# Routed experts: x ahead of h, four banks for y, and expert weights requested one piece at a time

### Which function is being tuned?

```python
def _attn_ref(q, k, v, g_norm):                     # 8 batches, 8 heads, 576 rows, 64 columns
    kv = np.einsum('bhsd,bhse->bhde', k, v)
    out = np.einsum('bhsd,bhde->bhse', q, kv)
    rms = np.sqrt(np.mean(out * out, axis=-1, keepdims=True) + 1e-06)
    return out / rms * g_norm
# x: (4608, 512)
def _moe_ref(x, w_in, w_out, alpha):                # dense, d_ff 2048
    h = x @ w_in
    g = np.maximum(h, 0.0) + alpha * np.minimum(h, 0.0)
    return g @ w_out
def _moe2_ref(x, w_gate, w_output_gate, w1, w2):    # routed, 8 experts, top 1, F 1024
    logits = x @ w_gate
    e_idx = np.argmax(logits, axis=1)
    probs = softmax(logits)
    gate_w = probs[np.arange(N), e_idx]
    eom = 1.0 / (1.0 + np.exp(-(x @ w_output_gate)))
    for e in range(E):
        mask = e_idx == e
        h = np.maximum(x[mask] @ w1[e], 0.0)
        out[mask] = gate_w[mask, None] * eom[mask, e, None] * (h @ w2[e])
```

### What does the change do?

Four things change together. GpSimd waits before each piece but the first of a half until the piece before it has landed. The y of successive units goes to two banks in turn, that of the last two units to two more, and TensorE starts a y when the one two units earlier has been copied. VectorE turns and splits x before h, and SyncE loads x before it stores h. At the start of the routed part the orders of all engines are changed: TensorE does two ys before the fifth h, and the last tile's metadata is scattered after the second expert's first half. The row numbers of a scatter are copied before the wait for y.

```diff
+        Y_BANKS = [psAcc[0], psO, psY, psH[0]]
-        def load_expert(engine, e, half, n):
+        def load_expert(engine, e, half, n, late=None):
             for ch in range(4):
+                if ch and late is not None:
+                    engine.wait_ge(stage2_in[ch - 1], 16 * late + 16)
+                    engine.sem_inc(pool_passed, 1)
                 load_piece(engine, e, 4 * half + ch, ch, n + ch)
 # SyncE
+            sp.wait_ge(tab_set, 1)
+            load_x(5, 1, 4)
+            load_x(6, 0, 5)
+            fetch_h(3, 3)
             sp.wait_ge(m_sorted, 16 * TG * TILES)
             load_meta(2, 0, 1)
             load_meta(3, 1, 1)
+            store_h(4, 0, 3)
             load_meta(4, 0, 2)
-            fetch_h(3, 3)
-            store_h(4, 0, 3)
-            sp.wait_ge(tab_set, 1)
-            load_x(5, 1, 4)
-            load_x(6, 0, 5)
             fetch_h(4, 0)
             def unit(v, r, n, m):
-                store_h(v + 2, r, v + 1)
                 load_x(v + 4, r, v + 3)
                 load_meta(v + 2, r, n + 1)
+                store_h(v + 2, r, v + 1)
                 fetch_h(v + 2, r)
 # GpSimd
             def scatter(u, of, n, last, m):
-                pool.wait_ge(uy_set, u + 1)
                 unit_meta(pool, u, of, n)
-                if not (isinstance(m, int) and m == 0):
-                    pool.wait_ge(scattered[last], 16 * m)
                 nc.gpsimd.tensor_copy(uid[:, of:of + 1], ...
                 pool.wait_ge(uid_set, u + 1)
+                pool.wait_ge(uy_set, u + 2)
+                if not (isinstance(m, int) and m == 0):
+                    pool.wait_ge(scattered[last], 16 * m)
...
-            for t in range(TILES):
+            for t in range(TILES - 1):
                 sort_rows(t)
+            sort_y(TILES - 1)
             pool.wait_ge(early_set, 4)
-            load_expert(pool, early_expert(pool, SECOND), 0, 8)
+            load_expert(pool, early_expert(pool, SECOND), 0, 8, 0)
+            sort_meta(TILES - 1)
             scatter(0, 0, 0, 1, 0)
-            load_expert(pool, early_expert(pool, SECOND), 1, 12)
+            load_expert(pool, early_expert(pool, SECOND), 1, 12, 1)
             scatter(1, 1, 0, 0, 1)
-            load_expert(pool, early_expert(pool, THIRD), 0, 16)
+            load_expert(pool, early_expert(pool, THIRD), 0, 16, 2)
 # (and in the loop: late = 2 * turn + 1 and 2 * turn + 2)
 # ScalarE
+            act.sem_inc(uy_set, 1)
-                nc.scalar.activation(out_sb[to], psAcc[0][:, :], ACT.Copy,
+                nc.scalar.activation(out_sb[to], Y_BANKS[to][:, :], ACT.Copy,
             uh_high(0, 1, -1)
+            y_high(0, 0, 0)
             uh(3, 0)
             uh(3, 1)
             ux_high(4, 0, 3)
-            y_high(0, 0, 0)
-            uh(4, 0)
+            y_high(1, 1, 0)
             expert_high(0, 0)
             expert_high(0, 1)
-            uh(4, 1)
+            uh(4, 0)
             expert_high(0, 2)
             expert_high(0, 3)
-            y_high(1, 1, 0)
+            uh(4, 1)
             ux_high(5, 1, 4)
+            y_high(2, 0, 1)
             for n in range(4):
                 expert_high(1, n)
-            y_high(2, 0, 1)
 # VectorE (start of the routed part, cut: h_turn(0) before table_turns, uh_low(1, ...) between
 # the parts of the table, x of unit 4 after the whole table, uh_low(2, ...) before expert_low(0, ...))
             def unit(v, r, n, m):
                 x_turn_u(v + 3, 1 - r, m + 1)
+                ux_low(v + 3, 1 - r)
                 h_turn(v + 1)
-                ux_low(v + 3, 1 - r)
 # TensorE
-            def y_unit(u, half, turn=0):
+            def y_unit(u, half, to, turn=0):
-                        mm = pe.matmul(psAcc[0][:, :], uhT[...], W[...],
+                        mm = pe.matmul(Y_BANKS[to][:, :], uhT[...], W[...],
...
-            y_unit(0, 0)
-            y_unit(0, 1)
-            h_unit(4, 0, 0, 3)
-            h_unit(4, 0, 1, 3)
+            y_unit(0, 0, 0)
+            y_unit(0, 1, 0)
+            y_unit(1, 0, 1)
+            y_unit(1, 1, 1)
             (the table's matmuls)
-            y_unit(1, 0)
-            y_unit(1, 1)
-            y_unit(2, 0)
-            y_unit(2, 1)
+            h_unit(4, 0, 0, 3)
+            h_unit(4, 0, 1, 3)
+            y_unit(2, 0, 0)
+            y_unit(2, 1, 0)
...
+            y_unit(done, 0, 2, turn)
+            y_unit(done, 1, 2, turn)
+            pe.wait_ge(uh_set, 2 * done + 3)
+            y_unit(done + 1, 0, 3, turn)
+            y_unit(done + 1, 1, 3, turn)
```

More of the change, by code:

```diff
@@ L668, in sort_rows, with sort_y @@
             def sort_rows(t):
+                sort_y(t)
+                sort_meta(t)
+            def sort_y(t):
                 pool.wait_ge(slot_set, t + 1)
@@ L680, in sort_rows, with sort_meta @@
                                             y_sb[:, m, :], None).then_inc(x_sorted, 16)
+            def sort_meta(t):
                 pool.wait_ge(meta_set, 2 * t + 2)
@@ L721, in unit @@
                     load_expert(pool, pool.value_load(tab[0:1, NEXT, bass.ds(u, 1)], min_val=0, max_val=E - 1),
-                                1, 8 * turn + 12)
+                                1, 8 * turn + 12, 2 * turn + 1)
                 scatter(v, r, n, 1 - r, m)
@@ L727, in unit @@
                     load_expert(pool, pool.value_load(tab[0:1, AFTER, bass.ds(u, 1)], min_val=0, max_val=E - 1),
-                                0, 8 * turn + 16)
+                                0, 8 * turn + 16, 2 * turn + 2)
             over_units(pool, done, unit)
@@ L1391, in _ @@
             ux_low(3, 1)
+            h_turn(0)
             table_turns()
-            h_turn(0)
             expert_low(-1, 2)
@@ L1400, in _ @@
             table_units()
+            uh_low(1, 0)
             table_rest()
+            table_offsets()
+            uh_low(1, 1)
+            table_experts()
             x_turn_u(4, 0, 2)
             ux_low(4, 0)
[L1404 to L1408, removed]
             dve.wait_ge(tab_mm, 1)
@@ L1411, in _ @@
                           ).then_inc(tab_set, 1)
+            h_turn(2)
+            uh_low(2, 0)
+            uh_low(2, 1)
             for n in range(4):
                 expert_low(0, n)
-            uh_low(2, 0)
-            uh_low(2, 1)
             x_turn_u(5, 1, 2)
@@ L1418, in _ @@
             h_turn(3)
+            uh_low(3, 0)
+            uh_low(3, 1)
             for n in range(4):
                 expert_low(1, n)
-            uh_low(3, 0)
-            uh_low(3, 1)
             def unit(v, r, n, m):
@@ L1680, in y_unit @@
                     for hp, wp in PARTS:
-                        mm = pe.matmul(psAcc[0][:, :], uhT[:, hp, cc, :], W[:, bass.ds(turn % 2, 1), wp, col:col + DM],
+                        mm = pe.matmul(Y_BANKS[to][:, :], uhT[:, hp, cc, :], W[:, bass.ds(turn % 2, 1), wp, col:col + DM],
                                        start=(cc == 0 and (hp, wp) == PARTS[0]),
@@ L1690, in unit @@
                 h_unit(v + 2, r, 1, v + 1, turn)
-                y_unit(v, 0, past_turn)
-                y_unit(v, 1, past_turn)
+                y_unit(v, 0, r, past_turn)
+                y_unit(v, 1, r, past_turn)
             over_tiles(pe, tile)
@@ L1733, in _ @@
             over_units(pe, done, unit)
[L1734 to L1737, removed]
+            turn = turn_of_unit(done)
+            y_unit(done, 0, 2, turn)
+            y_unit(done, 1, 2, turn)
+            turn = turn_of_unit(done + 1)
+            pe.wait_ge(uh_set, 2 * done + 3)
+            y_unit(done + 1, 0, 3, turn)
+            y_unit(done + 1, 1, 3, turn)
 _INS = ["q", "k", "v", "g_norm", "moe_w_in", "moe_w_out", "moe_alpha", "moe2_w_gate", "moe2_w_output_gate",
```

### What did one profiled run look like?

How to read it: one execution, slowest core, us unless ns; L and a number is a source line. 1 busy time by engine, 2 the same in 40 slices (tenths; PEclk the granted TensorE clock), 3 DMA queues, 4 the chain that set the end, 5 groups by cost and what they waited for, 6 DMA issues and landing times.

```text
span 1389.8 us, 29006 instructions
## 1 busy us (share of the span) xinstructions
PE 1347.3 (97%) x8727; PEld 1158.7 (83%) x8728; DVE 833.6 (60%) x1957; ACT 485.5 (35%) x1031; POOL 166.1 (12%) x237
## 2 busy tenths in 40 slices
PE   7899999999999999999999999997999999999997
PEld 6788888888888889888889898976887887778775
DVE  3686666676756575757676665667345355555542
ACT  3443332323332332323232322235344345455532
POOL 2000100010010101010101010112111112222211
PEclk9999999999999999999999999999999999999999
DMA  7546434233334231424332221468556448878843
GB/s 192 145 107 125 128 94 126 69 101 89 106 102 111 92 96 56 130 91 104 103 92 69 69 69 51 132 167 260 187 182 217 139 155 253 263 236 261 256 154 106
DMA packets 227464, 190.51 MB, mean 137 GB/s; under 512 B 101978, under 2 KB 185450, under 8 KB 227370
## 3 DMA queue, kind: packets, MB, share of 16 engines
q1 hardware_dynamic: 208682, 136.11, 34.5%
q0 software_dynamic: 15952, 51.69, 11.1%
q10 hardware_dynamic: 2736, 1.48, 0.5%
HBM read 130.40 MB, written 58.79 MB: 136 GB/s over the span
## 4 chain that ended last, share of the span: by engine, by line
PE 80%; DMA 7%; DVE 3%; SPq 3%; ACT 3%; issue 2%; ACTq 1%; DVEq 0%; POOLq 0%; POOL 0%
PE psAcc L1570 27%; PE psH L1558 27%; PE psH L1667 12%; PE psAcc L1681 10%; DMA AR<-hs 3%; DMA hs<-AR 2%; PE psOY L1504 1%; PE psOY L1466 1%; SPq L565 1%; DMA AR<-in_v_dram 1%; SPq L544 1%; DMA sorted_m<-gate_mem 1%; PE psOY L1525 1%; DMA AR<-sorted_x 1%; DVE AR L1181 1%
## 5 line engine op out<-in xcount | busy, mean ns | idle before, releaser
L1570 PE MATMUL psAcc<-W,XG 128*128 128x512 f32 x1728 | 426.1, 397 | 0.0
L1558 PE MATMUL psH<-XG,W 128*128 128x384 f32 x2304 | 419.8, 336 | 3.9 <-DVE XG L1071 1.5
L1558 PEld LDWEIGHTS psH<-XG,W 128*128 128x128 f32 x2304 | 403.2, 188 | 13.7 <-issue 2.8
L1570 PEld LDWEIGHTS psAcc<-W,XG 128*128 128x128 f32 x1728 | 319.5, 188 | 71.6 <-DVE XG L1188 6.9
L842 ACT ACTIVATE XG<-AR 128x128 fp32r<-128x128 f32 (+1 forms) x384 | 129.6, 363 | 495.3 <-DVE AR L1184 450.0
L1667 PE MATMUL psH<-W,XG 128*128 (+1 forms) x984 | 234.5, 394 | 16.3 <-DVE XG L1356 15.8
L1667 PEld LDWEIGHTS psH<-W,XG 128*128 128x128 f32 x984 | 186.0, 190 | 59.1 <-issue 20.8
L1681 PE MATMUL psAcc<-W,XG 128*128 (+1 forms) x984 | 230.2, 390 | 3.5 <-ACT AR L921 3.5
L1181 DVE TENSOR_SCALAR AR<-psH,acol 128x384 f32<-128x384 f32 x192 | 117.3, 611 | 182.9 <-PE psH L1558 181.3
L1681 PEld LDWEIGHTS psAcc<-W,XG 128*128 128x128 f32 x984 | 184.5, 188 | 43.0 <-issue 4.8
L1188 DVE TENSOR_TENSOR XG<-AR,XG 128x128 fp32r<-128x128 f32 (+1 forms) x384 | 137.8, 359 | 57.6 <-ACT XG L842 26.9
(11 more groups left out here) (204 smaller groups left out, 722.1 us busy)
## 6 DMA issues: line engine op xcount, KB each, us to landing
AR<-in_moe_w_dram POOLq DMA_DIRECT2D x60, 512.0 KB, 7.1
hs<-AR SPq DMA_DIRECT2D x41, 512.0 KB, 2.8
AR<-hs SPq DMA_DIRECT2D x164, 128.0 KB
AR<-sorted_x SPq DMA_DIRECT2D x172, 64.0 KB, 2.2
AR<-in_k_dram SPq DMA_DIRECT2D x16, 576.0 KB, 4.3
rows<-AR SPq DMA_DIRECT2D x33, 256.0 KB, 2.1
AR<-rows SPq DMA_DIRECT2D x132, 64.0 KB, 2.0
AR<-rows SPq DMA_DIRECT2D x11, 768.0 KB, 4.7
```

The costliest lines, as they stand in the source:

```text
L1558: mm = pe.matmul(psH[f % 2][:, 0:TILE], w_in_v[:, wp, cc, f * P:(f + 1) * P], xT[:, b, xp, cc, :], start=(cc == 0 and (wp, xp) == PARTS[0] ...
L1570: mm = pe.matmul(psAcc[m][:, :], gT[:, (FC * t + f) % 3, gp, m * P:(m + 1) * P], w_out_v[:, wp, f, :], start=(f == 0 and (gp, wp) == PARTS ...
```

### How long did it take before?

| | |
|---|---|
| median of 3 runs | 1399.28 us (1394.81 to 1400.01) |
| the profiled execution's own time | 1391.44 us |
| its span | 1389.8 us |
| TensorE matmuls busy | 1347.3 us (97%) |
| VectorE, ScalarE, GpSimd busy | 833.6 us (60%), 485.5 us (35%), 166.1 us (12%) |
| mean granted TensorE clock | 0.994 |
| routed part from 1010 us on: TensorE busy | 362.16 of 380 us |
| expert pieces asked for by GpSimd | 60 of 512 KB, median 7.1 us from issue to landing |

### Did it help?

Change in run time: +4.8%.

The changed kernel takes 1462.04 us, the median of 4 runs (1460.49 to 1464.89), against 1397.26 us of 4 runs of the kernel before: a ratio of 1.0481, 95% interval 1.0441 to 1.052. It is slower by some 65 us, where 1388 us was forecast.

The account below looks back on a forecast made before the run. TensorE sets the time, busy 1347.3 of 1389.8 us. Gains of 5 + 7 + 3.5, about 15 us, less 4 us for late pieces, gave 1388 us as likeliest, 8 times in 10 between 1376 and 1402.

Parts of the forecast that it names:

- the price of the pacing: Expert-weight requests: pieces one at a time take 4 to 5 us, a half 16 to 20 us, just fitting every 18 us.
- 4 us for pieces that come late: Routed part: ScalarE waits for late pieces in front of work that TensorE needs; 4 us taken off the gain.
- strongest way to the other side: Five short experts: lone piece 6 us, half 24 us against 18, losing up to 6 us per half; about 1415 us; slower 0.16.
- 7 us to x ahead of h in the loop: From 1000 us on: TensorE's 8.7 us wait for the low half of x nearly all goes, say 7.
- 5 us to the orders at the start: Start of routed part: y of two units before the fifth h wins back about half of some 11 us.
- 3.5 us to the end: End: two waits of 1.3 us for the copy of y go, and about 1 us through row numbers copied early.
- TensorE's idle time is what counts: Whole kernel: TensorE is busy 1347.3 of 1389.8 us; its idle time and the work after its last matmul can be won.
- the landings get shorter with fewer pieces under way: Weight pieces: 7.1 us median landing when requested 1.1 us apart, estimated 4 to 5 us each alone on the queue.
- What the last tile's metadata costs behind three landings: Start of routed part: the new orders put the last tile's metadata behind three landings; no size given.

### Why was the prediction wrong?

**The main cause.** The changed kernel took 1462.04 us, some 65 us more than the kernel before, and the loss is due to the pacing, GpSimd's wait for a piece of expert weights to land before it asks for the next. The change without that wait took 1390.14 us, 0.37% less than the kernel before; the wait alone, put into the kernel before, made it take 1477.35 us, 5.8% more.

**The step that failed: the price of the pacing.** The prediction put a lone piece at 4 to 5 us, hence a half (four pieces) at 16 to 20 us, held it against some 18 us from one half to the next, found that it just fits, and took off 4 us for pieces that come late. The landing was right, 4.4 us at the median. What was left out is the way from a landing to the next request: in the loop of the changed kernel the requests of a half stand 5.6 us apart (12 halves, first to fourth request 16.8 us on average). With the last landing that is 21.2 us for a half. And the next half doesn't start there: the last piece has still to be split, in order with the other work, and finished units are scattered. In the stretch of short experts the starts of nine halves in a row stood 24.9 us apart on average in the changed kernel (1186.00 to 1385.53 us) and 18.75 us before (1160.20 to 1310.21 us). So the pace of the weights set the pace of that part.

The prediction named this as its strongest way to the other side, with about 1415 us, and gave anything slower 0.16. Its reason there, a landing of 6 us, was not met, but its price of up to 6 us per half was: the halves stood 6.2 us further apart. Its sum was too low by its own terms, since the two halves of each of five experts at up to 6 us are up to 60 us, where 1415 us stands for 27 us above the forecast.

On the landing the Trainium skill, page "DMA: Bandwidth & Descriptors", section "Anatomy of one DMA — SWDGE (gpsimd) path", gives about 2.0 us plus the bytes at 436 GB/s, which is an estimate of 3.2 us for 512 KB and 2.6 us for 256 KB. Measured here beside the other traffic were 4.4 and 3.2 us: by these two points, as an estimate, some 2 us that don't depend on the bytes, as on the page, but 1.2 us for 256 KB, twice the page's 0.6. The measurement decides.

**What the lateness costs TensorE.** The prediction had seen that ScalarE waits for a late piece in front of work that TensorE needs; 4 us was too little for it. ScalarE takes the four pieces of a half in its program order, ahead of the h and x of the unit at hand. Its waits for landings went from 0.8 to 78.2 us, and TensorE's own waits from 900 us on from 19.7 to 70.5 us. Ahead of each of TensorE's ten waits of more than 4 us, ScalarE had stood 3.7 to 4.1 us for the last piece of a half. The largest, 16.93 us, came at the start of the routed part, where the second expert's second half is asked for between 956.69 and 974.74 us (952.41 to 955.79 before): ScalarE copied its four pieces at 962.88, 969.25, 974.12 and 979.06 us, each after a wait for its landing, and only then came to the next h and x. With the first three halves unpaced the kernel took 1448.18 us, ratio 1.0369 in place of 1.0481, so the start has 16 us of the loss and the loop most of the rest.

**The clock, which the sum left out.** Matmuls were busy for 20.0 us more for the same work. Behind each of the ten waits of 4.46 to 16.93 us the batch of 24 matmuls took 7.10 to 8.64 us in place of 5.60, with the granted clock at 0.64 to 0.79 of full speed over such a batch, and the batch behind it was at 5.60 us again. Full speed is 2.4 GHz. Within the batch of 8.64 us the clock was at 0.50, the 1.2 GHz level, from its start at 1288.60 to 1294.00 us, and at 1.00 from 1295.50 us on. The same was to be read before the change, 7.18 us behind a wait of 4.85 us and 7.37 us behind one of 2.27 us, and the prediction counted it only as something to win. The Trainium skill, page "TensorE: Matmul & The Clock Gate", section "What's actually happening", says that the clock of an idle TensorE falls to half rate and that activity gives it back; by that rule, the trace agrees. The length of a wait alone does not settle its cost: in the unpaced kernel the batch behind a wait of 3.53 us took 7.36 us and the one behind 3.50 us took 5.72 us.

**It is the duration, not the blocking.** With two pieces under way GpSimd still waits for landings, but a half's requests span 8.4 us on average in the loop and the kernel took 1384.97 us, 0.83% less than the kernel before (interval 0.47 to 1.19%). With the pacing kept and each piece cut to 256 KB, so that it landed in 3.2 us and the requests stood 4.15 us apart, it took 1405.37 us, 0.85% more than the kernel before. Its GpSimd has every wait of the changed kernel and four fifths of the loss are gone, so what is paid is the duration of a half and not the handshakes. Late scatters are not it either: in the changed kernel ScalarE stood only once for more than 3 us for a scatter to be through, 6.49 us ahead of 1001.62 us, and TensorE's next wait ends more than 60 us later.

**The gain was 5 us, not 15.** The prediction gave 7 us to x ahead of h in the loop, 5 us to the orders at the start and 3.5 us to the end; without the pacing all of it together was worth 5 us (0.17 to 0.57%). The term of the gain that failed is the 7 us. It held that once x goes first, the wait for a late h does no harm, since h is wanted a batch later. In the unpaced kernel TensorE's waits in the loop came to 11.0 us, no less than the 8.7 us for x of before: VectorE stands 7.31 us before the late h, ScalarE 8.88 us, the weights' split of 4.63 us comes next, and then the next unit's x is late. Storing h after the loads of x has a price as well: ScalarE's waits for a store of h come to 38.0 us with the new orders and 9.0 us with the old. With the loop's old orders the unpaced kernel took 1391.39 us, ratio 0.9987, which its interval doesn't tell from the 0.9963 of the new. The end did nearly as forecast: before, the last two batches of y waited 1.29 and 1.37 us for the copy of the one ahead, and in the unpaced kernel, with banks of their own, they follow without a wait; from TensorE's last matmul to the end it was 5.8 us before and 5.3 us after. That is 3.2 us for the 3.5. The orders at the start gained about half of their 5 us: in place of waits of 4.85, 0.87 and 2.27 us the unpaced kernel has 1.67, 1.30 and 4.34 us, 7.3 us for 8.0, and one slow batch of 7.05 us in place of two of 7.18 and 7.37, another 1.9 us.

**What was right.** TensorE's idle time is what counts; the landings get shorter with fewer pieces under way (7.1 to 4.4 us); and pieces come late for ScalarE in front of TensorE's work.

**What stays open.** What the last tile's metadata costs behind three landings: no run has it there without the rest of the pacing. Whether two pieces under way are better than all four: 0.9917 (0.9881 to 0.9953) and 0.9963 (0.9943 to 0.9983) overlap. And how much of the 1405.37 us with half the bytes is due to the lighter traffic.

### What carries over to other kernels?

Before transfers are put one behind the other, multiply the time from request to request, not the landing time, by their number, and hold it against the interval in which the buffers are used; here 4.4 us of landing were 5.6 us of pace, and a half of 21 us didn't fit where 18.75 us were given. If contention is the worry, try two under way first. An engine that takes late data in program order passes the delay on to everything behind it. Here, putting the wait for h behind the work on x mostly moved TensorE's idle time (11.0 us in the loop either way).

### What did the runs show of the hardware?

- Alone on GpSimd's queue, with the core's other traffic beside it, 512 KB landed in 4.4 us and 256 KB in 3.2 us at the median; four requested 1.1 us apart landed in 7.1 us each. So four asked for at once are through in about 11 us (3.4 + 7.1, an estimate), and one by one in 21.
- What a wait of TensorE costs in clock is not in proportion to its length. Behind 16.93 us the batch took 7.10 us, behind 4.46 us it took 8.52 us, in place of 5.60.
- Short waits can cost as much: before the change, behind a wait of 2.27 us the granted clock was 1.00 during the wait, 0.50 from 966 to 968 us, within the batch, and the batch took 7.37 us; behind a wait of 2.42 us the batch took 5.70 us.
